# Half of the first head's q first, and one copy of g moved from DVE to ACT, in a fused attention and expert kernel

## The chip, the cores and the metric

The kernel runs on one core of a Trainium2 chip. The metric is device time in microseconds (us); lower is better. TensorE is written PE, VectorE DVE, ScalarE ACT, GpSimd POOL and SyncE SP, as in the profile.

## The reference, cut to what matters

```python
def _attn_ref(q, k, v, proj):                       # q, k, v: (2, 8, 768, 64), proj: (64, 6)
    q_bits = (np.einsum('bhsd,dk->bhsk', q, proj) > 0).astype(np.int64)
    k_bits = (np.einsum('bhsd,dk->bhsk', k, proj) > 0).astype(np.int64)
    powers = 2 ** np.arange(n_bits)
    q_bucket, k_bucket = np.sum(q_bits * powers, axis=-1), np.sum(k_bits * powers, axis=-1)
    mask = q_bucket[:, :, :, None] == k_bucket[:, :, None, :]
    scores = np.where(mask, scale * np.matmul(q, k.transpose(0, 1, 3, 2)), -1000000000.0)
    scores = scores - np.max(scores, axis=-1, keepdims=True)
    attn = np.exp(scores)
    attn = attn / (np.sum(attn, axis=-1, keepdims=True) + 1e-09)
    return np.matmul(attn, v)

def _moe2_ref(x, w_in, w_out):                      # x: (1536, 512), w_in: (512, 2048)
    h = x @ w_in
    return ((h * (1.0 / (1.0 + np.exp(-1.702 * h)))) @ w_out)
```

Between the two stands a soft mixture of 8 experts with 4 slots each: logits `x @ phi`, a softmax over tokens that fills 32 slots, two matmuls an expert, and `c @ slot_out`, where `c` is a softmax over the slots. The last layer can therefore take its input as `c` (1536 x 32) times `g = slot_out @ w_in` (32 x 2048).

## The kernel before, in words

**Attention.** The 16 heads follow one another: head 0, a loop over heads 1 to 12 in pairs, heads 13 to 15 written out. A head is made of 6 query tiles of 128 rows. For each tile PE writes scores into PSUM (`scores`, line 573: 4 matmuls of 384 columns), DVE finds the row's smallest value and a bias (`mins`, lines 982 to 987), ACT takes the exponential (`exps`, line 852), PE turns the result (`transpose_probs`, line 583) and ACT or DVE copies it out. Scores run two tiles ahead, so that the scores of tile p + 2 wait for `probs_ready` of tile p. The values are multiplied a head later (`times_v`, line 593).

**What the scores read.** Four tiles a head, each [128, 768] in fp32r: `stack_a1` and `stack_a2` hold q (stationary), `stack_b1` and `stack_b2` hold k (moving). `a1` and `b1` hold the rounded value in one half of the partitions and what rounding left in the other; `a2` and `b2` hold the missing product in partitions 0 to 63, and 32 rows of hash bits under it. Columns 0 to 383 (`0:HC`) of `a1` and `a2` belong to query tiles 0 to 2, columns 384 to 767 (`HC:S`) to tiles 3 to 5; of `b1` and `b2` every tile reads all columns. The bits come from PE's hashes (`hashes`, line 563: 4 matmuls) by DVE (`take_hashes`, line 992) as four pieces of 32 rows: pieces 0 and 2 are the left and right half of q's, pieces 1 and 3 those of k's.

**Start of head 0.** No DMA moves bits here. ACT writes `a1` (line 869), the lower half of `b2` (line 870) and the four pieces of bits (line 877); DVE writes `b1` in two steps (lines 1014 and 1018); POOL writes the lower half of `a2` (line 499). PE fills the time ahead with `warm` matmuls on ones (line 558): 7 before the first hashes, 5 before head 1's hashes, 3 before the scores. A matmul in fp32 is two records in the trace.

**Start of head 1.** ACT writes `a1` and the lower half of `b2`, POOL does `b1` (lines 504 and 510), the lower half of `a2` (line 499) and the scaling of the bits (`scale_bits`, line 516). SP then moves the bits by four DMAs (line 420), and ahead of the first scores of head 1 PE waits for them (`bits_in`, line 629), after the exponential of tile 4 of head 0.

**Entry of the gated layer.** When `g` is there, DVE splits it into a rounded part and a rest (`g_part`, lines 1114 and 1116). `g_stack` has four bands of 32 partitions, bands 0 and 2 with the rounded part, bands 1 and 3 with the rest, and is filled in four column pieces of 512. ACT copies bands 0 and 2, DVE bands 1 and 3 (`place_g`, line 400): the first piece before the first round, the three others in rounds 0 to 2. A round `s` has one matmul of line 810 (three rounds ahead), ACT's sigmoid (line 960) and rounding of a block of `w_out` (line 950), DVE's product, cast and rest (lines 1147, 1135, 1137) and its `split_w` (line 1123), and 12 matmuls of lines 831 to 833, which wait for `g_split` and, in the first 16 rounds, `w_split`. The order on every engine is written by hand:

```python
nc.vector.tensor_tensor(gated[:, s % 2, :], ps[:, fi % 4, :], sig[:, s % 4, :], ALU.mult)\
    .then_inc(gate_ready, 1)
split_gated(s)
if s + 1 < NQ:
    place_g(nc.vector.tensor_copy, 1, s + 1).then_inc(g_placed[1], 1)
if s + 1 < FC:
    split_w(s + 1)
```

## Time and profile before

| | us |
|---|---|
| median of 3 runs | 452.68 |
| lowest, highest | 452.4, 453.7 |
| the profiled execution | 453.35 |
| its span, first to last instruction | 451.6 |
| PE busy | 439.5 |
| DVE busy | 281.9 |
| ACT busy | 240.8 |
| POOL busy | 131.7 |

The profile is of one execution. Busy times are sums over an engine's instructions, and a share of the span says nothing about which wait ended last. The span leaves 1.75 us of the execution's own time outside. Of the places that the change touches, the start lies in the first 24 us, and the entry of the gated layer between 300 and 319 us.

### The profile page before, as it was taken

What the parts mean: (1) busy time and instruction counts of PE and PEld (TensorE: products, weight loads), DVE (VectorE), ACT (ScalarE), POOL (GpSimd) and SP (SyncE); (2) the same over time, 40 slices, a digit from 0 to 9 for tenths busy, and PEclk for the clock granted to TensorE, in tenths of its full rate; (3) what the DMA queues carried; (4) which work ended last, traced back from release to release, by engine and by line L of the source; (5) the groups of instructions that cost most, each with busy time, mean ns of one, the idle gap of its engine ahead of it and who ended that gap; (6) DMA issues with size and microseconds to landing.
All of it is one profiled execution on the core that took longest, in us unless ns stands there. A gap on an engine that the chain in (4) does not pass through costs nothing.

```text
span 451.6 us, 8054 instructions
## 1 busy us (share of the span) xinstructions
PE 439.5 (97%) x2887; PEld 321.0 (71%) x2887; DVE 281.9 (62%) x595; ACT 240.8 (53%) x485; POOL 131.7 (29%) x101
## 2 busy tenths in 40 slices
PE   7899999999999999999989999999999999999996
PEld 5776767767677676776756654366888888888885
DVE  2777776767667676676752611049997676557661
ACT  5688777787778787787873411047332312222211
POOL 3477555775557755577000000000000000000000
PEclk9899999999999999999999999999999999999999
DMA  5454543545535455357518389991000200020002
GB/s 176 163 173 161 184 153 132 164 157 184 160 127 166 157 181 171 119 170 245 178 39 304 159 324 399 408 390 65 1 1 1 93 1 0 2 93 1 1 0 93
DMA packets 27512, 64.29 MB, mean 142 GB/s; under 512 B 2912, under 2 KB 7008, under 8 KB 26976
## 3 DMA queue, kind: packets, MB, share of 16 engines
q1 hardware_dynamic: 27200, 63.38, 40.4%
q10 hardware_dynamic: 288, 0.59, 0.4%
q8 instruction: 15, 0.25, 0.2%
q14 instruction: 9, 0.07, 0.0%
HBM read 57.87 MB, written 3.15 MB: 135 GB/s over the span
## 4 chain that ended last, share of the span: by engine, by line
PE 92%; DVE 4%; ACT 2%; DMA 1%; issue 1%; SPq 0%; ACTq 0%
PE ps L573 17%; PE ps L593 15%; PE ps L583 13%; PE ps L831 9%; PE ps L833 9%; PE ps L832 9%; PE ps L754 3%; PE ps L735 3%; PE ps L563 3%; PE ps L558 2%; PE ps L810 2%; PE ps L662 1%; ACT arena L852 1%; DVE low_raw L982 1%; DMA arena<-in_qk 1%; PE ps L602 1%
## 5 line engine op out<-in xcount | busy, mean ns | idle before, releaser
L982 DVE TENSOR_REDUCE low_raw<-ps 128x1 f32<-128x768 f32 x96 | 91.6, 954 | 57.9 <-PE ps L573 56.0
L852 ACT ACTIVATE arena<-ps,exp_bias,exp_scale 128x768 f32<-128x768 f32 x96 | 95.2, 991 | 18.3 <-DVE exp_bias L987 17.4
L573 PE MATMUL ps<-stack_b,stack_a 96*128 96x384 f32 (+1 forms) x384 | 92.9, 364 | 2.9 <-ACT arena L852 2.9
L846 ACT COPY arena<-ps 128x384 f32<-128x384 f32 x160 | 69.9, 478 | 32.4 <-PE ps L583 32.3
L573 PEld LDWEIGHTS ps<-stack_b,stack_a 96*128 96x128 f32 (+1 forms) x384 | 63.3, 191 | 31.2 <-ACT arena L852 18.2
L583 PE MATMUL ps<-const,arena 128*128 128x128 f32 x576 | 79.6, 274 | 1.3 <-ACT arena L846 1.3
L831 PE MATMUL ps<-w_high,g_high 128*128 128x512 f32 x192 | 75.0, 391 | 1.2 <-DVE g_low L1137 1.2
L833 PE MATMUL ps<-w_high,g_low 128*128 128x512 f32 x192 | 74.7, 389 | 0.0
L832 PE MATMUL ps<-w_low,g_high 128*128 128x512 f32 x192 | 74.7, 389 | 0.0
L583 PEld LDWEIGHTS ps<-const,arena 128*128 128x128 f32 x576 | 69.2, 141 | 5.3 <-ACT arena L852 1.5
L960 ACT ACTIVATE arena<-ps 128x512 f32<-128x512 f32 x48 | 28.3, 599 | 79.6 <-PE ps L810 79.6
L593 PE MATMUL ps<-arena 128*64 128x384 f32 x384 | 68.8, 494 | 0.0
L1147 DVE TENSOR_TENSOR arena<-ps,arena 128x512 f32<-128x512 f32 x48 | 33.0, 688 | 19.8 <-ACT arena L960 19.8
L593 PEld LDWEIGHTS ps<-arena 128*64 128x64 f32 x384 | 24.8, 136 | 28.5 <-issue 28.5
L831 PEld LDWEIGHTS ps<-w_high,g_high 128*128 128x128 f32 x192 | 36.0, 188 | 10.0 <-issue 2.6
L535 POOL TENSOR_TENSOR stack_a<-arena,const 128x768 fp32r<-128x768 f32 x14 | 20.5, 1467 | 74.1 <-PE ps L573 62.4
L833 PEld LDWEIGHTS ps<-w_high,g_low 128*128 128x128 f32 x192 | 36.0, 188 | 7.5
L832 PEld LDWEIGHTS ps<-w_low,g_high 128*128 128x128 f32 x192 | 36.0, 188 | 7.4
L1137 DVE TENSOR_TENSOR g_low<-arena,g_high 128x512 fp32r<-128x512 f32 x48 | 33.2, 693 | 1.7
L499 POOL TENSOR_TENSOR stack_a<-arena,stack_a 64x768 fp32r<-64x768 f32 x16 | 29.2, 1824 | 6.2 <-ACT stack_a L869 6.1
L510 POOL TENSOR_TENSOR stack_b<-arena,stack_b 64x768 fp32r<-64x768 f32 x15 | 27.3, 1819 | 1.2
L1135 DVE CAST g_high<-arena 128x512 fp32r<-128x512 f32 x48 | 20.5, 428 | 4.7
(110 smaller groups left out, 410.4 us busy)
## 6 DMA issues: line engine op xcount, KB each, us to landing
ring_lo<-in_moe_w SPq DMA_DIRECT2D x6, 2048.0 KB, 12.2
ring_lo<-in_moe_w SPq DMA_DIRECT2D x12, 1024.0 KB, 5.4
arena<-in_qk SPq DMA_DIRECT2D x31, 384.0 KB, 3.4
arena<-in_moe_w SPq DMA_DIRECT2D x3, 2048.0 KB, 8.1
out<-ring_lo SPq DMA_DIRECT2D x12, 256.0 KB, 2.1
arena<-in_v SPq DMA_DIRECT2D x15, 192.0 KB, 2.4
x_sb<-in_moe_w SPq DMA_DIRECT2D x1, 2048.0 KB, 8.9
ring_lo<-in_moe_w_in SPq DMA_DIRECT2D x1, 2048.0 KB, 22.3
```

What stands on the lines that cost most here:

```text
L499: nc.gpsimd.tensor_tensor(stack_a2[r][lower, :], src[lower, 0, :], stack_a1[r][lower, :], ALU.subtract)\
L573: last = nc.tensor.matmul(s_ps[p % 2][:, c, :], a[r][0:used, rows], b[r][0:used, cols], start=(a is stack_a1), stop=(a is stack_a2))
L583: last = nc.tensor.transpose(ring[b][:, j * P:(j + 1) * P], probs[:, p % 2, kt * P:(kt + 1) * P], ident[:, :])
L593: last = nc.tensor.matmul(o_ps[x * D:(x + 1) * D, :], nat_v[:, r, kt, :], probs_t[:, at:at + HALF, kt, :], start=(kt == 0), stop=(kt == TI ...
L831: nc.tensor.matmul(ps[:, 4 + tt, :], g_high[:, s % DEEP, rows], w_h, start=(fi == 0), stop=False)
L832: nc.tensor.matmul(ps[:, 4 + tt, :], g_high[:, s % DEEP, rows], w_l, start=False, stop=False)
L833: last = nc.tensor.matmul(ps[:, 4 + tt, :], g_low[:, s % DEEP, rows], w_h, start=False, stop=(fi == FC - 1))
L846: nc.scalar.copy(probs_t[:, place(r, p), b * HALF:(b + 1) * HALF, :], ring[b].rearrange("p (a s) -> p a s", a=HALF)).then_inc(t_taken[b], 1)
L852: nc.scalar.activation(probs[:, p % 2, :].rearrange("p (c s) -> p c s", c=2), s_ps[p % 2], ACT.Exp, bias=exp_bias[:, r, p:p + 1], scale=ex ...
L982: nc.vector.tensor_reduce(low, s_ps[p % 2], axis=AX.XY, op=ALU.min).then_inc(min_found, 1)
L1137: nc.vector.tensor_tensor(g_low[:, s % DEEP, :], gated[:, s % 2, :], g_high[:, s % DEEP, :], ALU.subtract)\
L1147: nc.vector.tensor_tensor(gated[:, s % 2, :], ps[:, fi % 4, :], sig[:, s % 4, :], ALU.mult)\
```

## The change

**In the start of head 0.** ACT's `a1` is written in two halves, the left one first, the right one after two pieces of bits. POOL's lower half of `a2` is written in two halves as well; the left one counts `first_low`, the right one waits for `k_low`. ACT writes bit pieces 0 and 1 before, piece 2 after, the right half of `a1`; piece 3 goes to DVE. DVE's line 1018 gets a wait for `first_low`. PE's first scores wait for the left half alone; the scores of tile 3 wait for `q_low` and `late_bits`. DVE, not ACT, writes the lower half of head 1's `b2`. DVE's two first `mins` stand together, ahead of head 1's `take_hashes`. PE's warm matmuls are 11, 5 and 0 in place of 7, 5 and 3.

**In the gated layer.** In rounds 0 to 2 ACT copies bands 0, 2 and 1, DVE band 3 alone.

```diff
@@ -394,11 +398,11 @@
 
-        def place_g(copy, y, j):
-
-            for x in (y, y + 2):
+        def place_g(copy, rows, j):
+
+            for x in rows:
                 last = copy(g_stack[x * QUAD:(x + 1) * QUAD, j * BANK:(j + 1) * BANK],
-                            g_part[j * QUAD:(j + 1) * QUAD, y, :])
+                            g_part[j * QUAD:(j + 1) * QUAD, x % 2, :])
             return last
@@ -518,9 +522,15 @@
             pool.wait_ge(qk_in[0], 2 * DMA)
-            low_q(0, 0, both)
+            pool.wait_ge(first_high, 1)
+            nc.gpsimd.tensor_tensor(stack_a2[0][lower, 0:HC], both[lower, 0, 0:HC], stack_a1[0][lower, 0:HC], ALU.subtract)\
+                .then_inc(first_low, 1)
+            pool.wait_ge(k_low, 1)
+            pool.wait_ge(q_high, 1)
+            nc.gpsimd.tensor_tensor(stack_a2[0][lower, HC:S], both[lower, 0, HC:S], stack_a1[0][lower, HC:S], ALU.subtract)\
+                .then_inc(q_low, 1)
             pool.wait_ge(qk_in[1], 2 * DMA)
-            pool.wait_ge(k_low, 1)
+            pool.wait_ge(q_low, 1)
             high_k(1, both_second)
@@ -603,7 +613,7 @@
             pe.wait_ge(ones_set, 1)
-            warm(3, 7)
+            warm(3, 11)
             pe.wait_ge(consts_in, DMA)
@@ -611,11 +621,11 @@
             hashes(both_second)
-            warm(3, 3)
-            pe.wait_ge(q_low, 1)
+            pe.wait_ge(first_low, 1)
             pe.wait_ge(k_low, 1)
             pe.wait_ge(k_again, 1)
             pe.wait_ge(first_bits, 1)
+            pe.wait_ge(first_bits_dve, 1)
             scores(0, 0, 0)
@@ -627,6 +637,9 @@
                         pe.wait_ge(bits_in[1 - r], (k + 1) * NQ * DMA)
+                    if isinstance(m, int) and m == 0 and p + 2 == HALF:
+                        pe.wait_ge(q_low, 1)
+                        pe.wait_ge(late_bits, 1)
                     pe.wait_ge(probs_ready, m * TILES + p + 1)
@@ -864,22 +877,23 @@
 
-            def high_q_and_k_again(r, src):
-
-                nc.scalar.activation(stack_a1[r][:, :], src[:, 0, :], ACT.Copy, scale=q_scale).then_inc(q_high, 1)
-                nc.scalar.activation(stack_b2[r][0:D, :], src[0:D, 1, :], ACT.Copy, scale=k_scale[0:D, :])\
-                    .then_inc(k_again, 1)
-
-            high_q_and_k_again(0, both)
-            act.wait_ge(hash_taken, 1)
-            for j in range(NQ):
+            def first_half_bits(j):
+
                 rows = slice(j * QUAD, (j + 1) * QUAD)
-                last = nc.scalar.activation(
+                return nc.scalar.activation(
                     (stack_a2, stack_b2)[j % 2][0][D:D + QUAD, (j // 2) * HC:(j // 2 + 1) * HC],
                     bits[rows, :], ACT.Copy, scale=bit_times[rows, :])
-            last.then_inc(first_bits, 1)
+
+            nc.scalar.activation(stack_a1[0][:, 0:HC], both[:, 0, 0:HC], ACT.Copy, scale=q_scale).then_inc(first_high, 1)
+            nc.scalar.activation(stack_b2[0][0:D, :], both[0:D, 1, :], ACT.Copy, scale=k_scale[0:D, :])\
+                .then_inc(k_again, 1)
+            act.wait_ge(hash_taken, 1)
+            first_half_bits(0)
+            first_half_bits(1).then_inc(first_bits, 1)
+            nc.scalar.activation(stack_a1[0][:, HC:S], both[:, 0, HC:S], ACT.Copy, scale=q_scale).then_inc(q_high, 1)
+            first_half_bits(2).then_inc(late_bits, 1)
             act.wait_ge(qk_in[1], 2 * DMA)
-            high_q_and_k_again(1, both_second)
+            nc.scalar.activation(stack_a1[1][:, :], both_second[:, 0, :], ACT.Copy, scale=q_scale).then_inc(q_high, 1)
             exps(0, 0, 0)
@@ -939,7 +953,7 @@
             act.wait_ge(g_steps, 1)
-            place_g(nc.scalar.copy, 0, 0).then_inc(g_placed[0], 1)
+            place_g(nc.scalar.copy, (0, 2), 0).then_inc(g_placed[0], 1)
 
@@ -960,7 +974,8 @@
                     if s + 1 < NQ:
-                        place_g(nc.scalar.copy, 0, s + 1).then_inc(g_placed[0], 1)
+                        act.wait_ge(g_steps, 2)
+                        place_g(nc.scalar.copy, (0, 2, 1), s + 1).then_inc(g_placed[0], 1)
                     if s + 1 < FC:
@@ -1014,14 +1029,24 @@
             take_hashes()
+            dve.wait_ge(hash_taken, 1)
+            rows = slice((NQ - 1) * QUAD, NQ * QUAD)
+            nc.vector.tensor_scalar(stack_b2[0][D:D + QUAD, HC:S], bits[rows, :], bit_times[rows, :], None, ALU.mult)\
+                .then_inc(first_bits_dve, 1)
             dve.wait_ge(k_high, 1)
+            dve.wait_ge(first_low, 1)
             nc.vector.tensor_tensor(stack_b1[0][D:P, :], both[D:P, 1, :], stack_b1[0][D:P, :], ALU.subtract)\
                 .then_inc(k_low, 1)
+            dve.wait_ge(k_again, 1)
+            dve.wait_ge(qk_in[1], 2 * DMA)
+            nc.vector.tensor_scalar(stack_b2[1][0:D, :], both_second[0:D, 1, :], k_scale[0:D, :], None, ALU.mult)\
+                .then_inc(k_again, 1)
             mins(0, 0, 0)
+            mins(0, 0, 1)
             dve.wait_ge(hash_ready, 2)
-            dve.wait_ge(first_bits, 1)
+            dve.wait_ge(first_bits_dve, 1)
+            dve.wait_ge(late_bits, 1)
             take_hashes()
-            mins(0, 0, 1)
 
@@ -1115,7 +1140,7 @@
             dve.wait_ge(g_steps, 2)
-            place_g(nc.vector.tensor_copy, 1, 0).then_inc(g_placed[1], 1)
+            place_g(nc.vector.tensor_copy, (1, 3), 0).then_inc(g_placed[1], 1)
 
@@ -1148,7 +1173,7 @@
                     if s + 1 < NQ:
-                        place_g(nc.vector.tensor_copy, 1, s + 1).then_inc(g_placed[1], 1)
+                        place_g(nc.vector.tensor_copy, (3,), s + 1).then_inc(g_placed[1], 1)
                     if s + 1 < FC:
```

DVE's order at the start of the program, before (`b_51` is `stack_b1` of head 0, `b_55` its `stack_b2`, `b_52` and `b_56` those of head 1, and likewise `a_49`, `a_53`, `a_50`, `a_54` for q):

```order
L1014 TENSOR_SCALAR stack_b_51<-arena,const 128x768 [waits qk_in0,consts_in]
L992 TENSOR_SCALAR bits<-ps,const 128x384 [waits hash_ready]
L1018 TENSOR_TENSOR stack_b_51<-arena,stack_b_51 64x768 [waits k_high]
L982 TENSOR_REDUCE low_raw<-ps 128x1 [waits scores_ready]
L984 TENSOR_SCALAR exp_scale<-low_raw 128x1 [waits min_found]
L987 TENSOR_SCALAR exp_bias<-low_raw,exp_scale 128x1 [waits scale_found]
L992 TENSOR_SCALAR bits<-ps,const 128x384 [waits first_bits,hash_ready]
L982 TENSOR_REDUCE low_raw<-ps 128x1 [waits scores_ready]
```

and with the change:

```order
L1029 TENSOR_SCALAR stack_b_51<-arena,const 128x768 [waits qk_in0,consts_in]
L1007 TENSOR_SCALAR bits<-ps,const 128x384 [waits hash_ready]
L1034 TENSOR_SCALAR stack_b_55<-bits,const 32x384 [waits hash_taken]
L1038 TENSOR_TENSOR stack_b_51<-arena,stack_b_51 64x768 [waits first_low,k_high]
L1042 TENSOR_SCALAR stack_b_56<-arena,const 64x768 [waits qk_in1,k_again]
L997 TENSOR_REDUCE low_raw<-ps 128x1 [waits scores_ready]
L999 TENSOR_SCALAR exp_scale<-low_raw 128x1 [waits min_found]
L1002 TENSOR_SCALAR exp_bias<-low_raw,exp_scale 128x1 [waits scale_found]
L997 TENSOR_REDUCE low_raw<-ps 128x1 [waits scores_ready]
L999 TENSOR_SCALAR exp_scale<-low_raw 128x1 [waits min_found]
L1002 TENSOR_SCALAR exp_bias<-low_raw,exp_scale 128x1 [waits scale_found]
L1007 TENSOR_SCALAR bits<-ps,const 128x384 [waits late_bits,first_bits_dve,hash_ready]
```

DVE now does a piece of bits and head 1's copy of keys, both mins come before the hashes, and the subtraction for `b_51` has a wait for POOL.

ACT's order at the same place, before:

```order
L869 ACTIVATE stack_a_49<-arena,const 128x768 [waits qk_in0,consts_in]
L870 ACTIVATE stack_b_55<-arena,const 64x768
L877 ACTIVATE stack_a_53<-bits,const 32x384 [waits hash_taken]
L877 ACTIVATE stack_b_55<-bits,const 32x384
L877 ACTIVATE stack_a_53<-bits,const 32x384
L877 ACTIVATE stack_b_55<-bits,const 32x384
L869 ACTIVATE stack_a_50<-arena,const 128x768 [waits qk_in1]
L870 ACTIVATE stack_b_56<-arena,const 64x768
L852 ACTIVATE arena,row_sum<-ps,exp_bias,exp_scale 128x768 [waits min_ready] x2
```

and with the change:

```order
L887 ACTIVATE stack_a_49<-arena,const 128x384 [waits qk_in0,consts_in]
L888 ACTIVATE stack_b_55<-arena,const 64x768
L883 ACTIVATE stack_a_53<-bits,const 32x384 [waits hash_taken]
L883 ACTIVATE stack_b_55<-bits,const 32x384
L893 ACTIVATE stack_a_49<-arena,const 128x384
L883 ACTIVATE stack_a_53<-bits,const 32x384
L896 ACTIVATE stack_a_50<-arena,const 128x768 [waits qk_in1]
L865 ACTIVATE arena,row_sum<-ps,exp_bias,exp_scale 128x768 [waits min_ready] x2
```

Two pieces of bits stand ahead of the right half of `a_49`, one behind it, and `b_56` is gone from this engine.

ACT's order in the gated layer from the end of its first piece of `g_stack` to the second round, before:

```order
L400 COPY g_stack<-arena 32x512 [waits g_steps]
L400 COPY g_stack<-arena 32x512
L950 CAST w_high_60<-arena 128x512 [waits wout_first,hid_ready]
L960 ACTIVATE arena<-ps 128x512 [waits h_ready]
L400 COPY g_stack<-arena 32x512 x2
L950 CAST w_high_60<-arena 128x512 [waits wout_first]
```

and with the change:

```order
L404 COPY g_stack<-arena 32x512 [waits g_steps]
L404 COPY g_stack<-arena 32x512
L964 CAST w_high_60<-arena 128x512 [waits wout_first,hid_ready]
L974 ACTIVATE arena<-ps 128x512 [waits h_ready]
L404 COPY g_stack<-arena 32x512 [waits g_steps]
L404 COPY g_stack<-arena 32x512 x2
```

From the first round's copies on ACT issues three where it issued two.

## Rows read from the trace of the kernel before

**Rows 1.** The page: busy time of PE, and the chain that ended last.
```profile
PE 439.5 (97%) x2887; PEld 321.0 (71%) x2887; DVE 281.9 (62%) x595; ACT 240.8 (53%) x485; POOL 131.7 (29%) x101
...
PE 92%; DVE 4%; ACT 2%; DMA 1%; issue 1%; SPq 0%; ACTq 0%
```

**Rows 2.** The chain that ended last, 0 to 30 us: start us, us, what.
```profile
7.49 2.39 PE ps L558 x10
9.88 0.78 PE ps L563 x8
10.66 0.86 PE ps L558 x6
11.53 0.71 PE ps L573 x4
...
24.20 0.66 PE ps L583 x6
```

**Rows 3.** Line 558 on PE, 8.5 to 9.0, then 10.6 to 11.3 us: min/median/max ns.
```profile
L558 PE MATMUL ps<-ones x4: 421/421/421, 8.2 to 8.9; 128*128 128x128 f32 x4
...
L558 PE MATMUL ps<-ones x6: 275/275/377, 10.6 to 11.2; 128*128 128x128 f32 x6
```

**Rows 4.** Stretches: us, busy of PE, PEld, DVE, ACT, POOL, granted clock, DMA share, GB/s.
```profile
16.50:19.90 3.40, 3.25 (x12) 3.15 (x13) 2.44 (x7) 2.31 (x7) 0.00 (x0) 0.50 0.32 71
19.90:25.00 5.10, 4.83 (x34) 3.84 (x36) 3.79 (x8) 4.52 (x11) 2.75 (x2) 1.00 0.99 371
```

**Rows 5.** DVE in order of time; then the page's group of line 1137.
```profile
7.55 0.62 DVE L992 TENSOR_SCALAR bits<-ps,const 128x384 fp32r<-128x384 f32 x1 [0.97 <-PE ps L563]
8.20 1.48 DVE L1018 TENSOR_TENSOR stack_b<-arena,stack_b 64x768 fp32r<-64x768 f32 x1
...
L1137 DVE TENSOR_TENSOR g_low<-arena,g_high 128x512 fp32r<-128x512 f32 x48 | 33.2, 693 | 1.7
```

**Rows 6.** ACT in order of time: start us, us, what, [idle before, releaser].
```profile
8.20 0.61 ACT L877 ACTIVATE stack_a<-bits,const 32x384 fp32r<-32x384 f32 x1 [0.50 <-DVE bits L992]
```

**Rows 7.** POOL in order of time.
```profile
7.04 1.81 POOL L499 TENSOR_TENSOR stack_a<-arena,stack_a 64x768 fp32r<-64x768 f32 x1 [6.10 <-ACT stack_a L869]
9.82 1.47 POOL L504 TENSOR_TENSOR stack_b<-arena,const 128x768 fp32r<-128x768 f32 x1 [0.96 <-DVE stack_b L1018]
...
15.03 0.82 POOL L516 TENSOR_TENSOR bits<-bits,const 128x384 fp32r<-128x384 f32 x1
```

**Rows 8.** PE in order of time.
```profile
5.98 1.50 PE L563 MATMUL ps<-arena,const 128*32 128x384 f32 x8 [1.63 <-DMA arena<-in_qk]
...
14.83 0.96 PE L573 MATMUL ps<-stack_b,stack_a 128*128 128x384 f32 x4 [1.90 <-ACT arena L852]
...
19.23 1.27 PE L573 MATMUL ps<-stack_b,stack_a 128*128 128x384 f32 x4
...
23.26 0.94 PE L573 MATMUL ps<-stack_b,stack_a 128*128 128x384 f32 x4 [0.25 <-ACT arena L852]
```

**Rows 9.** SyncE's queue in order of time, and line 420's DMAs to landing.
```profile
17.79 0.59 SPq L420 DMA_DIRECT2D stack_b<-bits  x1
...
DMA to landing us min/median/max: 1.9/1.9/2.0
```

**Rows 10.** PE, line 810, one matmul a round of the gated layer.
```profile
315.64 0.39 PE L810 MATMUL ps<-c_t,g_stack 128*128 128x512 f32 x1
...
319.02 0.39 PE L810 MATMUL ps<-c_t,g_stack 128*128 128x512 f32 x1
...
321.97 0.39 PE L810 MATMUL ps<-c_t,g_stack 128*128 128x512 f32 x1
```

**Rows 11.** ACT and DVE, line 400, the pairs of rounds 0 and 1 of the gated layer.
```profile
303.97 1.25 ACT L400 CAST g_stack<-arena 32x512 fp32r<-32x512 f32 x2
...
306.38 1.25 ACT L400 CAST g_stack<-arena 32x512 fp32r<-32x512 f32 x2
...
305.89 0.85 DVE L400 CAST g_stack<-arena 32x512 fp32r<-32x512 f32 x2
```

More of the change, by code:

```diff
@@ L205, in kernel_program @@
         first_bits = sem("first_bits")
+        first_bits_dve = sem("first_bits_dve")
+        first_high = sem("first_high")
+        first_low = sem("first_low")
+        late_bits = sem("late_bits")
         bits_in = [sem(f"bits_in{r}") for r in range(2)]
```

## The prediction

> **What bounds the kernel now.** The page's busy times and the chain that ended last come first: PE is busy 97% of the span and makes up 92% of the chain [rows 1], so a cut elsewhere shows only where PE waits for it. Then the chain and the order of time in the two places that the change touches. At the start the chain runs on PE's own queue: hashes from 5.98 to 7.48 us behind an idle of 1.63 for q's DMA [rows 8], five warm matmuls (ten records) to 9.88, head 1's hashes to 10.66, three warm ones to 11.52, first scores at 11.53 [rows 2]. What the scores need was there earlier: DVE's subtraction ends at 9.68 [rows 5], and the four pieces of bits, of 0.61 each from 8.20, end about 10.68 (8.20 + 4 x 0.62) [rows 6]. So the last 0.86 us are warm matmuls and nothing else.
>
> Two more things are to be seen there. PE idles 1.90 us before tile 2's scores at 14.83 [rows 8], since they wait for tile 0's scores, minimum and exponential: 3.30 us from first scores to 14.83 whatever comes before. And PE's clock is not the same all along: warm records take 421 ns until 9 us and 275 ns from 10.6 [rows 3], eight hash records 1.50 us and then 0.78 [rows 2, 8], so the first ten microseconds pass at the half level (1.2 GHz) and the full one (2.4) comes between. After the idle before 14.83, the granted clock is 0.50 from 16.5 to 19.9 and 1.00 again behind it [rows 4].
>
> In the gated layer, line 810's matmul, one a round, steps 3.38 us from 315.64 to 319.02 and 2.95 from there to 321.97 [rows 10]. The longer rounds are those in which DVE copies two bands of `g_stack`, 0.85 us [rows 11]; the later ones are PE's own pace.
>
> **The change, part by part.**
>
> *Warm matmuls.* Four more ahead of the hashes, three fewer ahead of the scores. One costs about 0.48 at the half level (2.39 / 5) and 0.29 at the full (0.86 / 3) [rows 2]. Eleven from about 1.0 us, when the ones are set, would end at 6.3 by that; before, PE stood idle until q had landed, 5.98 [rows 8]. So I put the four at a delay of 0.1 to 0.3 us. What they may bring is the clock: PE no longer idles ahead of the hashes, and before, the full level came after PE had been busy without a gap from 5.98. If it comes by about 7 us, the hashes cost between 0.78 and 1.50, nearer the first, the five warm matmuls 10 x 0.143 = 1.43, head 1's hashes 0.78 [rows 2]. The queue then reaches the scores at 6.2 + 0.9 + 1.43 + 0.78 = 9.3. If the clock rises as late as before, it is 11.53 - 0.86 = 10.7.
>
> *What the scores wait for.* With the faster hashes DVE's bits (0.62) end near 7.7, ACT's two pieces (2 x 0.62) near 8.95 [rows 5, 6]. With the slow ones, as before, they end at 8.17 and 9.44. POOL's half of line 499 is not in the trace: at least half of 1.81 and at most the whole [rows 7]. It begins earlier than 7.04 by what ACT's shorter half saves, some 0.3. I take 0.95, from the size, and an end at 7.7. DVE's piece of bits has the columns of line 992, 0.62 [rows 5], which reads PSUM; it costs at most that and I put the lower end at half; 0.4 taken.
>
> DVE's subtraction of 64x768 took 1.48 us, during which POOL worked until 8.85; what is left from there is 0.83 [rows 5, 7]. The 128x512 one of line 1137 takes 0.69 with POOL idle, which scales to 1.04 at 768 columns. So the added wait for `first_low` costs DVE nothing that it did not pay already: POOL's half is over, and the subtraction takes 0.83 to 1.04. It ends at 7.7 + 0.4 + 0.9 = 9.0. The Trainium skill's page "SBUF — State Buffer" ("SBUF: two separate sides") says that DVE, with two SBUF inputs, and POOL hold a shared port pair for a whole instruction, the other blocked; the 1.48 agrees, and by that rule the order of the new waits is right.
>
> So bits and keys are ready at about 9.0, the queue at 9.3, and the first scores start between 9.2 and 9.9, **2.1 us earlier** than 11.53 as the value taken. With the late clock it is 0.85.
>
> *Order of DVE.* Tile 1's minimum no longer stands behind head 1's hashes, 0.62 us in the row of head 0's [rows 5]. ACT's second exponential and tile 3's scores come about 0.5 earlier against the first scores. *DVE's copy of head 1's keys*: one more instruction, 0.62 (384 columns of line 992) to 1.04 us (768 columns at line 1137's pace), from 9.0 to 9.65 or 10.05. The first minimum is due at 9.3 + 0.71 = 10.0: covered, or 0.05 late. *The second halves*: ACT's right half of q is ready near 9.55, piece 2 near 10.2, POOL's half at 10.6; tile 3's scores come near 13.8, so the new waits of PE are covered by 3 us.
>
> *Head 1's operands.* This is what is late next. POOL used to begin line 504 at 9.82 and to end scaling at 15.85 (15.03 + 0.82), 6.03 us in all [rows 7]. Now its second half of q goes first: from 9.65 to 10.6. Scaling ends at 10.7 + 6.03 = 16.7, 0.9 later. From there to the last landing it was 17.79 + 1.9 - 15.85 = 3.85 us [rows 9]. So the bits land at 20.6, where they did at 19.7. The scores that need them started at 23.26, with 3.5 us to spare [rows 8]. They come 3.68 + 0.35 us after the start of tile 4's scores (19.23), itself dependent on the clock. In the new order tile 4's would come 6.65 us behind the first scores at full clock (3.30, a tile's scores and transposes, 0.71 + 0.66, twice, and 0.6 of wait for tile 2's exponential) [rows 2], about 7.9 with a half-clock stretch like rows 4's. Head 1's scores then would be due at 9.4 + 6.65 + 3.7 = 19.75 or at 21.0, against a landing of 20.6. Taken: **20.9, so 2.3 us earlier** than 23.26, with ends 0.9 (late clock, half-clock stretch as before) and 2.7 (the landing). Past this point a shift stays: PE sets the pace to the end, and later DMAs are issued behind waits that shift with it.
>
> *The gated layer.* Three rounds were 0.43 longer than PE's pace: 1.29 us. DVE loses one copy a round, 0.42 of 3.40, and comes to 2.98. ACT gains one: its pairs lie 2.41 apart and hold two copies of 0.62 (303.97 to 306.38); with three the step is 3.03 [rows 11]. DVE's product waits for ACT's sigmoid, so the round is 3.03, 0.08 over PE's. 1.29 - 3 x 0.08 = **1.05 us gained**, between 0.8 and 1.29. The band 1 copies need `g_steps` at 2, long past.
>
> *Sum.* The profiled execution took 453.35 with 1.75 outside its span. 453.35 - 2.3 - 1.05 = 450.0. It stands 0.67 over the median of 452.68; from the median the same terms give 449.3. Some of that 0.67 may be the half-clock time at the start, of which the change removes a part, so I take a value between: **449.7**.
>
> **The rivals.** *Late clock:* the four warm matmuls don't bring the clock forward. First scores at 10.7, and 0.5 from DVE's order: 1.35 + 1.05 less, 450.3 to 451.0. For it: the rise may depend on more than the gap of 1.63. Against: that gap is the only idle between the first warm matmul and the rise. The Trainium skill's page "TensorE: Matmul & The Clock Gate" ("What's actually happening") says that idling throttles the array and sustained activity frees it, and that the moment varies from run to run; by this the gain at the start would vary too.
>
> *ACT becomes the bound in the gated layer*, if a third copy costs more than 0.62: at 0.9 each the round is 3.31 and the gain 0.2, total 450.5 to 451.8 with the weaker start. Both pairs in the rows took 1.25 us, whatever DVE did beside them, so I doubt it [rows 11].
>
> *Slower: head 1's bits.* PE's wait ahead of head 1's first scores takes the place of those removed. POOL's work for head 1 now stands behind its second half of q, which waits for DVE's subtraction and ACT's third piece, and a POOL instruction that meets one of DVE's can be held. It decides from a landing at 20.6 on; for the kernel to be slower by 0.3% (1.36 us, about what a measurement can tell from no change) it must come after 23.26 + 1.05 + 1.36 = 25.7. That is 5 us of delay, where the one collision in the trace cost 0.65 [rows 5, 7]. At a landing of 26 us the time would be about 454.4. By the Trainium skill's port rule ("SBUF — State Buffer") DVE's copy of keys, if it overlapped POOL's second half, would hold it by up to 0.6: bits at 21.2, gain 2.1, no change of sign.
>
> *The change does nothing at the start*, because the half-clock stretch of rows 4 grows by as much: 1.7 us lost (half of 3.4) against 2.3. Then 451.0 to 451.6.
>
> **How the numbers follow.** Forecast, early clock: 0.62. Late clock: 0.20. ACT bound: 0.05. Start given back to the clock: 0.10. Slower: 0.03. The range 448.6 to 451.2 takes in both bounds of the start (gain 0.9 to 2.7, and up to 0.4 for the 0.67), the gated 0.8 to 1.29, and the late clock. Faster by over 0.3% means under 451.3: the first two cases, most of the third and half of the fourth, 0.88. Same 0.09, slower 0.03.
>
> **What the new profile would show.** Warm records until about 6.2 and no idle before the hashes; hashes in well under 1.5 us; first scores at 9.2 to 9.9; DVE's subtraction in 0.83 to 1.04 us; tile 3's scores directly behind tile 0's transposes; head 1's scores near 20.9, released by the bits' DMA or by ACT; line 810 in steps of about 3.03 in the first rounds, then 2.95. A first score after 10.5, a half-clock stretch longer than before, or a step over 3.2 would make the forecast wrong.

## The result, and the profile after

| | before | with the change |
|---|---|---|
| median of 22 executions each, us | 452.82 | 451.75 |
| lowest to highest | 452.04 to 453.77 | 450.72 to 453.72 |
| profiled execution, its span | 453.35, 451.6 | 450.95, 449.2 |

The ratio is 0.9973, with a 95% interval of 0.9965 to 0.9981: 1.1 us in the medians. The forecast of 449.7 lay 3.0 below the median known then, 452.68, and 3.1 below this one. The two profiled executions differ by 2.4, more than twice as much; that is the first thing to explain. The executions with the change lie in groups: eleven at 450.7 to 451.5, ten at 452.0 to 452.5 and one at 453.7. So the median of 451.75 falls between two groups, and the profiled execution is one of the lower.

The page after: PE's share of the chain has gone from 92% to 93% [rows 1].

```profile
PE 438.2 (98%) x2889; PEld 321.2 (72%) x2889; DVE 281.1 (63%) x594; ACT 241.9 (54%) x487; POOL 131.9 (29%) x102
...
PE 93%; DMA 2%; DVE 2%; ACT 1%; SPq 1%; issue 1%; POOL 0%; ACTq 0%; DVEq 0%
```

PE at the start (start us, us, engine line op, count, idle before and its releaser) answers to [rows 2, 8]. Line 568 is `warm`, 573 `hashes`, 583 `scores`.

```profile
1.00 5.06 PE L568 MATMUL ps<-ones 128*128 128x128 f32 x22 [1.00 <-POOL ones L495]
6.03 0.99 PE L573 MATMUL ps<-arena,const 128*32 128x384 f32 x8
...
9.24 1.66 PE L583 MATMUL ps<-stack_b,stack_a 128*128 128x384 f32 x8
12.79 1.32 PE L583 MATMUL ps<-stack_b,stack_a 128*128 128x384 f32 x4 [1.89 <-ACT arena L865]
...
21.78 0.94 PE L583 MATMUL ps<-stack_b,stack_a 128*128 128x384 f32 x4 [0.81 <-DMA stack_b<-bits]
```

The warm matmuls end where q lands, and no idle stands before the hashes. These take 0.99 us where they took 1.50. First scores come at 9.24, not 11.53 (11.28 in the order of time, where a record starts while the one before it drains); tile 2's come 3.55 later after an idle of 1.89. But head 1's first scores start at 21.78, only 1.48 earlier than 23.26, behind an idle of 0.81 that a DMA of `bits` ends.

DVE in order of time [rows 5]:

```profile
7.74 0.42 DVE L1034 TENSOR_SCALAR stack_b<-bits,const 32x384 fp32r<-32x384 f32 x1
8.19 0.95 DVE L1038 TENSOR_TENSOR stack_b<-arena,stack_b 64x768 fp32r<-64x768 f32 x1
9.18 0.61 DVE L1042 TENSOR_SCALAR stack_b<-arena,const 64x768 fp32r<-64x768 f32 x1
```

The subtraction takes 0.95, not 1.48: POOL's half ends at 7.77, ahead of it. POOL [rows 7]:

```profile
6.77 1.00 POOL L526 TENSOR_TENSOR stack_a<-arena,stack_a 64x384 fp32r<-64x384 f32 x1 [5.83 <-ACT stack_a L887]
9.76 1.01 POOL L530 TENSOR_TENSOR stack_a<-arena,stack_a 64x384 fp32r<-64x384 f32 x1 [1.99 <-ACT stack_a L893]
10.92 1.47 POOL L508 TENSOR_TENSOR stack_b<-arena,const 128x768 fp32r<-128x768 f32 x1
...
16.13 0.82 POOL L520 TENSOR_TENSOR bits<-bits,const 128x384 fp32r<-128x384 f32 x1
```

The scaling ends at 16.95, 1.10 later than before. From there the chain that ended last runs by SP's issues and the last DMA of the bits to head 1's first scores:

```profile
16.98 0.61 SPq L424
...
18.89 2.64 DMA stack_b<-bits
21.54 0.25 issue
21.78 0.94 PE ps L583 x4
```

The last DMA of bits takes 2.64 us from issue to landing; it was 1.9 [rows 9]. In that stretch (17 to 22 us) the queues show something else: one packet of 16 KB, kind "instruction", which starts at 19.28 and takes 1.06 us on one of the 16 DMA engines that also move the bits. Before, the first such packet started at 25.9, after the landing (19.7).

```profile
q1 hardware_dynamic: 302, 0.36, 26.7%
q8 instruction: 1, 0.02, 1.3%
```

The last DMA of bits ends in one 4-byte packet on each of the 16 engines. In the trace of the change 15 of these are over by 20.51; the last ends at 20.95. In the stretch 20.6 to 21.2, ahead of the landing at 21.53, the queues show three packets, the last two of 1.5 KB and that 4-byte one:

```profile
DMA packets 3, 0.00 MB, mean 5 GB/s; under 512 B 1, under 2 KB 3, under 8 KB 3
```

The granted clock in two stretches (columns as [rows 4]): the half level, 0.50, now lies at 13.2 to 16.6, behind the idle of 1.89. It is as long as before.

```profile
9.80:13.10 3.30, 1.42 (x9) 1.09 (x8) 2.73 (x7) 2.62 (x5) 3.08 (x3) 1.00 0.38 142
13.20:16.60 3.40, 3.40 (x15) 3.21 (x14) 2.04 (x5) 2.27 (x5) 3.33 (x3) 0.50 0.22 81
```

In the gated layer line 823 is the round's matmul [rows 10], and ACT's line 404 copies three bands [rows 11]:

```profile
307.36 0.39 PE L823 MATMUL ps<-c_t,g_stack 128*128 128x512 f32 x1
...
310.53 0.39 PE L823 MATMUL ps<-c_t,g_stack 128*128 128x512 f32 x1
...
313.58 0.39 PE L823 MATMUL ps<-c_t,g_stack 128*128 128x512 f32 x1
...
316.62 0.39 PE L823 MATMUL ps<-c_t,g_stack 128*128 128x512 f32 x1
...
319.57 0.39 PE L823 MATMUL ps<-c_t,g_stack 128*128 128x512 f32 x1
```

```profile
305.57 1.88 ACT L404 CAST g_stack<-arena 32x512 fp32r<-32x512 f32 x3
```

The steps are 3.17, 3.05, 3.04 and then 2.95. Three copies take 1.88 us, as three times 0.62 would.

### The profile page after: what moved, and what is told of

Same layout as the page of the kernel before. It is cut to its first block, busy times and chain, and to the rows that moved or that the text cites. A ratio compares the mean times of both kernels' runs of the same rounds, so it can differ in the third digit from the quotient of the medians.

```text
span 449.2 us, 8064 instructions
## 1 busy us (share of the span) xinstructions
PE 438.2 (98%) x2889; PEld 321.2 (72%) x2889; DVE 281.1 (63%) x594; ACT 241.9 (54%) x487; POOL 131.9 (29%) x102
## 4 chain that ended last, share of the span: by engine, by line
PE 93%; DMA 2%; DVE 2%; ACT 1%; SPq 1%; issue 1%; POOL 0%; ACTq 0%; DVEq 0%
PE ps L583 17%; PE ps L603 15%; PE ps L593 13%; PE ps L844 10%; PE ps L846 10%; PE ps L845 10%; PE ps L767 3%; PE ps L748 3%; PE ps L573 2%; PE ps L823 2%; PE ps L568 2%; DMA arena<-in_qk 1%; PE ps L675 1%; PE ps L612 1%; ACT arena L865 1%; PE ps L809 1%
## 5 line engine op out<-in xcount | busy, mean ns | idle before, releaser
L1172 DVE TENSOR_TENSOR arena<-ps,arena 128x512 f32<-128x512 f32 x48 | 33.0, 688 | 19.5 <-ACT arena L974 19.5
L503 POOL TENSOR_TENSOR stack_a<-arena,stack_a 64x768 fp32r<-64x768 f32 x15 | 27.4, 1827 | 0.1
```

## The experiments

Each kernel was timed in five rounds beside the kernel before. Their before medians lay at 452.65 to 452.87.

**gated_only.** The kernel before with the gated layer's part alone.

```diff
-place_g(nc.scalar.copy, 0, s + 1).then_inc(g_placed[0], 1)
+act.wait_ge(g_steps, 2)
+place_g(nc.scalar.copy, (0, 2, 1), s + 1).then_inc(g_placed[0], 1)
...
-place_g(nc.vector.tensor_copy, 1, s + 1).then_inc(g_placed[1], 1)
+place_g(nc.vector.tensor_copy, (3,), s + 1).then_inc(g_placed[1], 1)
```

> The kernel before with the change of the gated layer alone (ACT copies bands 0, 2 and 1 in rounds 0 to 2, DVE band 3). Theory A: almost all of the 1.07 us that the medians moved comes from here; then it is 0.9 to 1.0 us below before in the medians, and line 810's steps in its trace are 3.05 to 3.15 in the first rounds where they were 3.40. Theory B: the two parts share the gain (the traces give the start 1.48 and the gated layer 0.96), and something later takes back 1.3 us; then this kernel alone is also about 1.0 below, and the start alone decides. If it is under 0.5 below, a later wait absorbs the gated layer's gain.

Measured: 451.62, ratio 0.9976 (0.9965 to 0.9986). That is 1.07 below its before, as much as the whole change. Its steps in line 810's place are 3.16, 3.03 and 3.04, then 2.95. Both theories expected about this, so start_only has to decide.

**start_only.** The change with the old `place_g`.

```diff
-place_g(nc.scalar.copy, (0, 2, 1), s + 1).then_inc(g_placed[0], 1)
+place_g(nc.scalar.copy, 0, s + 1).then_inc(g_placed[0], 1)
...
-place_g(nc.vector.tensor_copy, (3,), s + 1).then_inc(g_placed[1], 1)
+place_g(nc.vector.tensor_copy, 1, s + 1).then_inc(g_placed[1], 1)
```

> The change without its part in the gated layer. Theory A (the start gains little in most executions, since head 1's first scores end in a wait for their bits and before's executions vary by over a microsecond): 0.0 to 0.4 us below before in the medians. Theory B (the start gains the 1.48 us of the two traces): 1.2 to 1.6 below. In the trace PE's idle before head 1's first scores should end with the bits' DMA.

Measured: 452.33, ratio 0.9995 (0.9983 to 1.0008). The medians differ by 0.36, and the start part by itself can't be told from no change, although its first scores, at 9.41, are 1.9 to 2.1 us earlier than in [rows 2]:

```profile
9.41 1.66 PE L583 MATMUL ps<-stack_b,stack_a 128*128 128x384 f32 x8
...
22.24 0.94 PE L583 MATMUL ps<-stack_b,stack_a 128*128 128x384 f32 x4 [1.24 <-DMA stack_b<-bits]
```

In this trace PE waits 1.24 us for the bits, and head 1's scores start at 22.24. Theory A holds: the median lies in its 0.0 to 0.4, far from the 1.2 to 1.6 of theory B.

**before_again.** The kernel before, unchanged.

> The kernel before once more, unchanged, for a second trace. Its executions lie from 452.0 to 453.8. If they differ by when TensorE's clock rises at the start or by where its half-clock stretch lies, a trace at 452.0 to 452.6 shows the stretch of 16.5 to 19.9 us in another place or the first scores at another time than 11.53. If they differ elsewhere, the first 24 us are the same as in the first trace.

Measured: 452.47, ratio 0.9998 (0.9988 to 1.0009). The profiled execution took 452.40:

```profile
6.04 0.85 PE L563 MATMUL ps<-arena,const 128*32 128x384 f32 x8 [1.69 <-DMA arena<-in_qk]
...
10.40 1.66 PE L573 MATMUL ps<-stack_b,stack_a 128*128 128x384 f32 x8 [0.56 <-ACT stack_b L877]
...
22.19 0.93 PE L573 MATMUL ps<-stack_b,stack_a 128*128 128x384 f32 x4 [0.25 <-ACT arena L852]
```

The hashes pass at 0.85 us, so TensorE was at its full level by then (the record of the granted clock begins with 1.00 at 5.0 us; in the first trace at 9.7). The queue was done early, and ACT's fourth piece of bits released the first scores at 10.40. Head 1's started at 22.19. So one and the same kernel starts head 1 at 23.26 in one execution and 22.19 in another, and the forecast was made against the later.

**bits_earlier.** In the change, POOL scales head 1's bits before the lower half of its q.

```diff
 low_k(1, 1, both_second)
-low_q(1, 1, both_second)
 pool.wait_ge(k_low, 2)
 scale_bits(1)
+pool.wait_ge(bits_scaled, 1)
+low_q(1, 1, both_second)
```

> The change with one more edit: POOL scales head 1's bits before the lower half of its q, not after it, so that SP sends them 1.8 us earlier. If the wait for the bits holds PE before head 1's first scores (0.81 us of idle in the trace of the change), that idle goes and the kernel is 0.6 to 1.0 us below the change, 1.7 to 2.1 below before. If PE would have waited there for something else at the same time (q's lower half, ready 1.8 later than now, near 17.0, or the exponential of tile 4, near 20.7), it stays within 0.2 of the change.

Measured: 450.17 in five executions (450.0 to 450.25), ratio 0.9944 (0.9931 to 0.9957); 2.5 below its before and 1.6 below the change's first median, more than the 1.7 to 2.1 and 0.6 to 1.0 expected. Against the change's profiled execution it is 0.95. The wait moved but did not go, as it should have by the expectation:

```profile
8.91 1.65 PE L584 MATMUL ps<-stack_b,stack_a 128*128 128x384 f32 x8
...
20.82 0.95 PE L584 MATMUL ps<-stack_b,stack_a 128*128 128x384 f32 x4 [1.25 <-DMA stack_b<-bits]
```

The bits are issued 2.1 us earlier than in the change, but the last landing, of the DMA issued at 16.8, took

```profile
DMA to landing us min/median/max: 2.0/2.9/3.8
```

with the instruction packet at 18.0 to 19.5, in the middle of it.

**bits_earlier_again.** The same kernel, for more executions.

> The change with head 1's bits scaled before the lower half of its q, once more, to see whether 450.17 from five executions holds. The fetch falls into the bits' landing here too (3.8 us in the first trace), and their issue is 1.8 us earlier; so head 1's first scores start at 20.5 to 21.0, and the median is 450.0 to 450.6.

Measured: 449.96 (449.63 to 450.23), ratio 0.9934 (0.9921 to 0.9947). I had expected the packet in the landing again. Here it came at 19.4, after the bits had landed (2.0 us after issue), and head 1's scores started at 20.65 with no wait.

**after_again.** The change, unchanged.

> The change once more, for a second trace; its executions lie in two groups, about 450.7 to 451.5 and 452.0 to 452.5. Theory A (PE's wait for head 1's bits sets when head 1's first scores start, and the bits land later or earlier because a 16 KB instruction fetch on the same DMA engines, at 19.3 us in the first trace, falls into them): PE's idle before those scores ends with the bits' DMA again, between 0.5 and 1.3 us, and they start between 21.5 and 22.3. Theory B (the groups come from the half-clock stretch at 13 to 17 us): the wait for the bits is the same 0.81 and the start of head 1's scores moves with the stretch.

Measured: 451.33 in nine executions (450.65 to 453.94), ratio 0.998 (0.996 to 1.0). The profiled one took 453.64:

```profile
9.64 1.64 PE L583 MATMUL ps<-stack_b,stack_a 128*128 128x384 f32 x8
...
22.92 0.95 PE L583 MATMUL ps<-stack_b,stack_a 128*128 128x384 f32 x4 [1.88 <-DMA stack_b<-bits]
```

The wait before head 1's scores is now 1.88 us, the last landing

```profile
DMA to landing us min/median/max: 2.3/2.9/3.4
```

with the packet at 20.3. And behind that idle there is a second stretch at the half level, where the first trace had one (columns as before):

```profile
14.00:17.40 3.40, 3.40 (x16) 3.30 (x15) 2.42 (x5) 1.99 (x5) 3.27 (x3) 0.50 0.11 42
...
24.30:27.60 3.30, 3.30 (x16) 1.67 (x14) 1.54 (x4) 1.97 (x4) 1.60 (x2) 0.50 1.00 407
```

Theory A holds for what ends the wait, but both numbers lie beyond its ranges of 0.5 to 1.3 and 21.5 to 22.3. Neither theory had the second stretch; that of theory B was the one at 13 to 17 us. Three of the nine executions have the mean clock of two stretches (0.991 or 0.992) and take 453.6 to 453.9. That the longer wait brought on the second stretch is likely but not shown. I have no trace of an execution at 452.0 to 452.5.

**warm_only.** The kernel before with the warm matmuls of the change.

```diff
-warm(3, 7)
+warm(3, 11)
 ...
-warm(3, 3)
```

> The kernel before with the warm matmuls of the change alone (11, 5 and 0). ACT's fourth piece of bits then sets the first scores, at 10.3 to 10.5, and head 1's bits land at 19.7 as before, so nothing waits for them. Theory A (the start's gain in the change is lost in the wait for the bits that its POOL order brings): this gains 0.3 to 0.8 in the median over before, more than the whole start part (0.36). Theory B (a start earlier by a microsecond is lost whatever the order): within 0.2 of before.

Measured: 453.20, ratio 1.0005 (0.9994 to 1.0017): no gain, against the 0.3 to 0.8 of theory A, and although the first scores are 1.0 to 1.3 us earlier. The median is 0.43 above its before's, beyond theory B's 0.2, but by the interval it can't be told from before.

```profile
10.27 1.66 PE L573 MATMUL ps<-stack_b,stack_a 128*128 128x384 f32 x8 [1.26 <-ACT stack_b L876]
13.82 1.65 PE L573 MATMUL ps<-stack_b,stack_a 128*128 128x384 f32 x4 [1.89 <-ACT arena L851]
...
23.06 0.94 PE L573 MATMUL ps<-stack_b,stack_a 128*128 128x384 f32 x4 [0.25 <-ACT arena L851]
```

First scores at 10.27, released by ACT as expected, but tile 2's four matmuls take 1.65 us: in this trace the half level lasts from 13.0 to 19.8, twice as long as in [rows 4], and head 1 starts at 23.06. Seven of its twelve executions had such a mean clock (0.992) and took 453.1 to 453.8, the other five (0.996) 452.1 to 452.6. In the slower seven, what the earlier start gave, the longer stretch took.

**warm7.** The change with 7 warm matmuls ahead of the hashes.

```diff
-warm(3, 11)
+warm(3, 7)
```

> The change with 7 warm matmuls ahead of the hashes as before, not 11. If the four more bring the clock's rise forward, it comes at 8 us or later here in most executions, the first scores start at 10.0 to 10.7, not 9.24; but since the bits' wait stands behind them, the median moves by less than 0.4 against the change. If the rise is a matter of the execution and not of the warm matmuls (the second trace of before has it at 5.0), the first scores stay at 9.0 to 9.4.

Measured: 450.15 in six executions, ratio 0.9947 (0.9933 to 0.996). Fewer warm matmuls made it 1.2 faster than the change on the same chip (451.33), which neither alternative foresaw.

```profile
5.79 0.85 PE L573 MATMUL ps<-arena,const 128*32 128x384 f32 x8 [1.43 <-DMA arena<-in_qk]
...
8.85 1.64 PE L583 MATMUL ps<-stack_b,stack_a 128*128 128x384 f32 x8
...
20.73 0.95 PE L583 MATMUL ps<-stack_b,stack_a 128*128 128x384 f32 x4 [1.25 <-DMA stack_b<-bits]
```

The bits landed 2.0 us after issue, the instruction packet came at 24.6. The full level begins at 4.7 us, not at 8 or later, and none of the six executions shows a half-level stretch in its mean clock (1.0).

**warm7_again.** The same kernel.

> The change with 7 warm matmuls once more, to see whether 450.15 holds: six executions are few, and all of them had no half-clock stretch. If the fetch is what it avoids, the bits land 2.0 us after issue again, whatever the clock, and the median is at 450.0 to 450.8. If it was the clock's luck, some executions lie at 451.5 or above and the median is over 451.

Measured: 450.80 in six executions, ratio 0.9954 (0.9936 to 0.9972), four at 449.9 to 450.9 and two at 452.4. The profiled one was of the two:

```profile
5.75 1.51 PE L573 MATMUL ps<-arena,const 128*32 128x384 f32 x8 [1.41 <-DMA arena<-in_qk]
...
11.07 2.07 PE L583 MATMUL ps<-stack_b,stack_a 128*128 128x384 f32 x8
```

Again the bits landed in 2.0 us, but hashes and scores ran at the half level (1.51 and 2.07) and the first scores came at 11.07. Both alternatives of the expectation hold in part: the packet is avoided whatever the clock, and two executions are over 451.5. So 7 warm matmuls avoid the packet and risk a late clock.

**one_wide.** The change with four warm matmuls made into one of 512 columns: 12 PE instructions less, as long.

```diff
-warm(3, 11)
+warm(3, 7)
+nc.tensor.matmul(ps[:, 3, 0:BANK], ones[:, :], ones[:, 0:1].broadcast_to([P, BANK]), start=True, stop=True)
```

> The change with four of its eleven warm matmuls made into one of 512 columns: PE is kept as busy ahead of the hashes, with 12 instructions less in its program. In all ten traces so far the last of head 1's bits lands 1.9 to 2.0 us after its issue where the first 16 KB instruction fetch falls elsewhere (at 20.7 behind the landing, or after 23.8), and 2.6, 2.9, 3.4 and 3.8 where it falls at 18.0 to 20.3, into the transfers. With 16 instructions less (7 warm matmuls) the fetch was at 24.6. Theory A (the fetch belongs to PE's place in its program and delays the bits): the fetch is after 22 us, the last bits land 2.0 after issue, PE's idle before head 1's first scores falls below 0.6 us or to nothing, and the median is 0.5 to 1.2 below the change. Theory B (7 warm matmuls helped by the clock, not by the fetch): the median stays within 0.3 of the change, 451.0 to 451.6.

Measured: 450.14 (449.88 to 450.3), ratio 0.9938 (0.9925 to 0.9951). PE, then the instruction packet in the stretch 25 to 27 us, then the four landings of bits:

```profile
4.14 1.91 PE L617 MATMUL ps<-ones 128*128 128x512 f32 x2
...
9.17 1.66 PE L583 MATMUL ps<-stack_b,stack_a 128*128 128x384 f32 x8
...
21.01 0.94 PE L583 MATMUL ps<-stack_b,stack_a 128*128 128x384 f32 x4
```

```profile
q8 instruction: 1, 0.02, 2.9%
```

```profile
DMA to landing us min/median/max: 2.0/2.0/2.0
```

The same idle-free start as the change, a half-level stretch in the same place (13.05 to 16.5), and 1.2 us less than after_again's median, 1.6 less than the first. Theory A.

**many_narrow.** The four made into twelve of 32x32: 32 PE instructions more.

```diff
-warm(3, 11)
+warm(3, 7)
+for _ in range(12):
+    nc.tensor.matmul(ps[0:QUAD, 3, 0:QUAD], ones[:, 0:QUAD], ones[:, 0:QUAD], start=True, stop=True)
```

> The change with four of its eleven warm matmuls (16 PE instructions) made into twelve of 32x32 (48 instructions), about as long. Theory A (what matters is where the fetch falls against the bits' transfers, 17.0 to 21.0 us): with 32 instructions more the fetch moves ahead of 17 us, or is split so that none falls into the transfers; the last bits land 2.0 us after issue, and the median is near one_wide's, 450.0 to 450.6. Theory B (a shorter PE program helps): the bits land late as in the change or later, and the median is 451.3 or more. If the fetch moves into head 2's qk loads (10.8 to 14 us), it may delay those, which nothing waits for before 20 us.

Measured: 450.04 (449.83 to 450.3), ratio 0.9939 (0.9923 to 0.9954). The packet is there in the stretch 14.9 to 16.3, ahead of the bits' first issue:

```profile
4.29 1.29 PE L618 MATMUL ps<-ones 128*32 128x32 f32 x24
...
21.04 0.94 PE L583 MATMUL ps<-stack_b,stack_a 128*128 128x384 f32 x4 [1.25 <-DMA stack_b<-bits]
```

```profile
q8 instruction: 1, 0.02, 4.4%
```

The warm matmuls end at 5.6 us here, 0.5 earlier than in the change, with an idle of 0.52 behind them; the first scores come at 9.16 all the same. More instructions help as much as fewer. So it is the packet's place against the bits that matters, not the length of the program. All eleven executions of one_wide and many_narrow lie at 449.8 to 450.3, and none of the 31 of the change is below 450.6: with the packet out of the bits, all the groups of the change are gone.

**hashes_first**, and again. In the change, DVE takes head 1's hashes before tile 1's minimum, and POOL scales the bits before both lower halves.

```diff
+scale_bits(1)
+pool.wait_ge(bits_scaled, 1)
 low_k(1, 1, both_second)
+pool.wait_ge(k_low, 2)
 low_q(1, 1, both_second)
-pool.wait_ge(k_low, 2)
-scale_bits(1)
 ...
 mins(0, 0, 0)
-mins(0, 0, 1)
 ...
 take_hashes()
+mins(0, 0, 1)
```

> The change, with DVE's hashes of head 1 ahead of tile 1's minimum as before, and POOL scaling head 1's bits before both lower halves. The bits are issued from 13.1 us on and land near 17.7, two microseconds before the scores that need them, so that PE does not idle for them. POOL's lower half of q is done near 16.8. The price is tile 1's exponential 0.5 later. If the wait for the bits was the whole of what held back the start, it is 0.2 to 0.8 below bits_earlier (450.17). If the next limit is close (DVE and ACT between tile 0 and tile 4), it is within 0.3 of it, or above by up to 0.5.

> hashes_first once more: six executions gave 449.01 to 450.35. If it holds, the median is 449.2 to 450.0, 0.2 to 0.9 below one_wide and 1.4 or more below the change.

Measured: 449.53 and 450.18 in six executions each, ratios 0.9933 (0.9918 to 0.9948) and 0.9934 (0.9916 to 0.9952).

```profile
14.38 0.94 PE L584 MATMUL ps<-stack_b,stack_a 128*128 128x384 f32 x4 [0.30 <-ACT arena L866]
...
19.81 0.94 PE L584 MATMUL ps<-stack_b,stack_a 128*128 128x384 f32 x4 [0.20 <-ACT arena L866]
```

No wait for bits is left (their landing is at 16.8), at the price of 0.30 of idle before tile 3's scores. The executions fall in two groups by mean clock alone: at 1.0 they take 449.01 to 449.15, at 0.995 or 0.996 449.92 to 450.35. Without the bits' wait, one half-level stretch costs 1.1 us; with it, in one_wide and many_narrow, 0.3 at most. It beats both kernels, before by 2.5 to 3.2 us in the medians. In the medians it can't be told apart from bits_earlier and one_wide: the second time it was 450.18, above the 449.2 to 450.0 expected and no lower than one_wide.

**hashes_first_wide** (with the wide matmul) and **hashes_first_warm7**.

> hashes_first with the wide warm matmul of one_wide. In hashes_first the fetch (20.7) already falls behind the bits' landing (16.8), so moving it should change nothing: the median is within 0.3 of hashes_first, 449.2 to 449.9, with executions near 449.1 where there is no half-clock stretch and near 450.1 where there is. If it is below 449.2, the fetch cost something there too.

> hashes_first with 7 warm matmuls ahead of the first hashes. The bits land three microseconds before their use, so the fetch cannot matter; what is left is the clock. If the 11 warm matmuls bring the half-clock stretch by an earlier rise (half of the executions of hashes_first have one, at 449.9 to 450.4, the others at 449.0 to 449.2), fewer have it here, and the median is 449.0 to 449.4. If the stretch depends on the execution alone, the same two groups and a median of 449.3 to 449.9. If the later clock costs more than it saves, above 450.

Measured: 450.21 (0.9932, 0.9913 to 0.9951) and 450.71 (0.9956, 0.9939 to 0.9974). The first has its two groups, 448.8 to 449.0 and 450.2 to 450.3, where they were expected; the median falls into the upper one, beyond the 449.2 to 449.9 expected, and is no lower than hashes_first_again's. The second spreads from 448.9 to 452.7, and the third of its alternatives came true (above 450); its trace rises at 9.45 us. Seven warm matmuls cost more by the late clock than they save.

**One row from each of ten traces** ties all this together. The difference is the execution's time less the start of head 1's first scores, what is left from there to the end; the column of landings counts from the last issue:

| trace | execution | head 1's first scores | difference | last landing of bits | instruction packet |
|---|---|---|---|---|---|
| before | 453.35 | 23.26 | 430.09 | 1.9 | 25.9 |
| before_again | 452.40 | 22.19 | 430.21 | 1.9 | 25.6 |
| start_only | 452.34 | 22.24 | 430.10 | 2.9 | 19.4 |
| gated_only | 451.65 | 22.40 | 429.25 | 1.9 | 24.1 |
| the change | 450.95 | 21.78 | 429.17 | 2.6 | 19.3 |
| after_again | 453.64 | 22.92 | 430.72 | 3.4 | 20.3 |
| bits_earlier | 450.00 | 20.82 | 429.18 | 3.8 | 18.0 |
| warm7 | 450.01 | 20.73 | 429.28 | 2.0 | 24.6 |
| one_wide | 450.14 | 21.01 | 429.13 | 2.0 | 25.3 |
| many_narrow | 450.30 | 21.04 | 429.26 | 2.0 | 15.0 |

The first three have the old gated layer: 430.1. The others have the new one: 429.2, so it is worth 0.9. after_again has 1.5 more, and its second half-level stretch lies in that part. In the seven traces not in the table the difference is 430.3 in warm_only (old gated layer) and 429.1 to 429.6 in the others. All that the start does is in the third column.

In the four traces in which the packet falls into the transfers (start_only, the change, after_again, bits_earlier) the bits land 1.1 to 1.4 us after the packet's end, whether that is at 19.5, 20.3, 20.7 or 21.3 us. So the landing follows the packet there, and not the issue.

## Why the prediction was wrong, point by point

**Warm matmuls and clock: right.** The delay of the hashes was 0.05 us, not 0.1 to 0.3. In the eight traces with eleven warm matmuls as in the change (the change twice, start_only, warm_only, bits_earlier twice, hashes_first twice) the record of the full level begins at 4.3 to 7.2 us; in the six with seven it begins at 4.7, 5.0, 9.45, 9.7, 10.35 and 12.0. So they guard against a late rise and do not always bring an earlier one. I took the rise at 9.7 for the kernel's, from one execution.

**First scores: right.** 9.24, 9.64 and 9.41 in three traces, against 9.2 to 9.9. POOL's half took 1.00 (0.95 taken), DVE's piece 0.42 (0.4), the subtraction 0.95 (0.83 to 1.04), the copy of keys 0.61. The 0.95 with POOL idle beside the 1.48 with POOL at work is what the port rule of the Trainium skill's page "SBUF — State Buffer" ("SBUF: two separate sides") says.

**The gated layer: right.** 0.93 against 1.05: line 810's steps were 3.42, 3.39 and 3.38 before, and are 3.17, 3.05 and 3.04 now. The forecast was 3.03 for each. The first of them was longer, since DVE also waits 0.21 for ACT's rounded block, which the sum left out.

**Head 1's operands: this step failed**, twice. I wrote that the bits land at 20.6 and that head 1's scores come at 20.9, "2.3 us earlier than 23.26".

- *The landing.* Scaling ended at 16.95 in the first trace (16.7 foreseen) and at about 17.3 in after_again, since the chain from the hashes to POOL's second half moves with the clock. The larger miss was the 1.9 from the last issue to the landing, taken from before as if it belonged to the transfer: it was 2.6, 2.9 and 3.4 in the three traces of this start, because a 16 KB instruction packet fell into the transfers. In the change's own profiled execution head 1's scores came at 21.78, not 20.9, and the time was 450.95, not 450.0: the term accounts for the whole miss there. one_wide and many_narrow move the packet alone and have 2.0, with head 1 at 21.01 and 21.04: the 20.9 that I had worked out, and 450.1 in the median, where I had said 449.7. Against 451.33 and 451.75 for the change, the miss was worth 1.2 to 1.6 us.
- *The base.* 23.26 was a late execution. By the table's difference, an estimate, before's median of 452.82 has head 1 at 22.7 (452.82 - 430.1). I saw the 0.67 between profile and median and gave it half a sentence; it was the same quantity as the term.

Together, by the same estimate: the median of the change has head 1 at 451.75 - 429.2 = 22.55, where before's has 22.7. The start gained 0.15 in the medians (0.36 in start_only, and neither can be told from nothing), not 2.3, and the gated layer made the result.

A slip beside it: the forecast puts head 1's scores 3.68 + 0.35 us behind tile 4's and then adds 3.7 only. With both parts they are due at 20.1 or 21.35. The 20.9 lies between these too, so the slip did not decide.

**The rivals.** The slower one named the right place, PE's wait for head 1's bits, and a cause that the runs didn't show, POOL held by DVE: POOL's second half took 1.01 us, the first 1.00. The one in which the start is given back to the clock happened as well, in warm_only and in after_again's second stretch. Both had small chances, and I had them exclude each other: in after_again they came together. *Late clock* did not happen: no trace with eleven warm matmuls has the rise after 7.2 us. *ACT as bound* did not happen either: three copies took 1.88 us.

**Open.** That the packet belongs to PE's program rests on one_wide, many_narrow and the seven-warm kernels, which change PE's instructions alone and move it from 19.3 to 20.3 us to 24 or later, or to 15; the trace does not name its owner. By what rule it moves is open too: when it came, 86 to 92 of PE's records had begun in the change and 88 in many_narrow, but 121 in one_wide and 117 in warm7, and hashes_first, with the change's own PE program, has it at 20.7 (102 records). How often the change's executions have which landing is unknown; ten of the 22 lie at 452.0 to 452.5, and what they wait for was not traced. That neither of the two kernels with the packet moved has such executions speaks for the same cause.

## What to carry to other kernels

A transfer that the changed order makes the last arrival should be given the slack of its worst neighbour, not its quiet landing time: look in the queues' view for instruction packets near it, and whether the change moves them. Where executions of one kernel spread by more than the gain that is forecast, read the term's row in two traces before subtracting from it. A median that falls between two groups of executions belongs to neither of them, so look at the groups first. A number that can be subtracted in every trace (here the time from head 1's first scores to the end) separates the parts of a change better than the medians do.

## What the runs showed of the hardware

- An instruction packet of 16 KB takes 0.9 to 1.5 us on one DMA engine, and a 48 KB transfer spread over the engines, which lands 1.9 to 2.0 us after its issue otherwise, lands 0.6 to 1.8 us late when the packet falls into it. Its time moves with PE's instructions: 12 fewer moved it from 19.3 or 20.3 to 25.3 us, 32 more to 15.0, with warm matmuls of nearly the same length in all.
- The time at which the full level begins at the start differs by execution: 4.7 to 12.0 us with the same seven warm matmuls and an idle of 1.4 to 1.7 behind them, 4.3 to 7.2 with eleven and little or no idle. The Trainium skill's page "TensorE: Matmul & The Clock Gate" ("What you observe") gives the spread from run to run as 0.5 us either way; with an idle in between it was 7.3 here.
- An idle of 1.9 us in PE was followed by a half-level stretch of 3.4 us in some executions, of 6.8 in one (warm_only) and of none in others of the same kernel (hashes_first). Where nothing else waits, one such stretch costs 1.1 us.
